# Moving two of the six q and k transposing units of the next pair from the first head to the second

## What was changed

Two of the six units, K2 and Q0, leave the first head of a pair and stand behind the first score tile of the second head. The others move too: K0 and K1 stand one score tile later than before, and so do Q1 and Q2. The units themselves, and the order among them, are as before.

```diff
         for u in range(2):
             a, b, n = score[2 * u], score[2 * u + 1], natural(1 - u)
-            SEQ_A += [a[0], n[0], a[1], n[1], a[2], n[2], a[3], n[3], a[4]]
-            SEQ_A += [b[0], n[4], b[1], n[5], b[2], b[3], b[4]]
+            SEQ_A += [a[0], a[1], n[0], a[2], n[1], a[3], a[4]]
+            SEQ_A += [b[0], n[2], n[3], b[1], n[4], b[2], n[5], b[3], b[4]]
```

## The program it belongs to

```python
def _attn_ref(q, k, v, s):                       # q, k, v: (4, 8, 576, 64)
    scores = scale * np.matmul(q, k.transpose(0, 1, 3, 2))
    cum = np.cumsum(np.maximum(s, 0.0), axis=-1)
    bias = -(cum[:, :, :, None] - cum[:, :, None, :])
    scores = np.where(causal, -1e9, scores + np.minimum(bias, 0.0))
    scores = scores - np.max(scores, axis=-1, keepdims=True)
    attn = np.exp(scores)
    attn = attn / (np.sum(attn, axis=-1, keepdims=True) + 1e-09)
    return np.matmul(attn, v)

def reference(**kwargs):
    x = _attn_ref(...)          # first attention stage: where the change acts
    x = _moe_ref(x, ...)        # token mixing, then relu(u @ w_ch1) @ w_ch2
    return _moe2_ref(x, ...)    # a second attention, four experts behind a gate
```

## The kernel as it stood

| | |
|---|---|
| time, median of 3 runs | 940.49 us (938.48 to 942.21) |
| the profiled execution: time, span | 935.41 us, 933.6 us |
| granted clock of TensorE, mean | 0.996 |
| busy over the span: PE, DVE, ACT, POOL | 94%, 51%, 48%, 25% |
| the chain that ended last | PE 86%, issue 7%, DVE 4%, ACT 3% |

### Its profile

How to read it: one execution, slowest core, us unless ns; L and a number is a source line. 1 busy time by engine, 2 the same in 40 slices (tenths; PEclk the granted TensorE clock), 3 DMA queues, 4 the chain that set the end, 5 groups by cost and what they waited for, 6 DMA issues and landing times.

```text
span 933.6 us, 16925 instructions
## 1 busy us (share of the span) xinstructions
PE 878.3 (94%) x5229; PEld 741.7 (79%) x5229; DVE 477.8 (51%) x1245; ACT 449.7 (48%) x1154; POOL 232.7 (25%) x305
## 2 busy tenths in 40 slices
PE   7998998999989999999999999999999899999987
PEld 4777777777777788888888888888999787888965
DVE  6787887888878643221131113111334657465564
ACT  4787777777777433211111112111133667676665
POOL 3534536354433100000000000000002628163421
PEclk9999999999999999999999999999999899999999
DMA  8655555565411232300000000000001111212122
GB/s 198 159 129 153 151 136 147 129 157 141 114 44 32 91 113 90 91 1 1 1 0 1 1 1 1 0 1 1 1 1 26 26 40 40 84 44 72 32 72 68
DMA packets 94384, 60.42 MB, mean 65 GB/s; under 512 B 68214, under 2 KB 76636, under 8 KB 94332
## 3 DMA queue, kind: packets, MB, share of 16 engines
q1 hardware_dynamic: 93132, 59.44, 23.8%
q10 hardware_dynamic: 1200, 0.30, 0.1%
HBM read 41.24 MB, written 4.91 MB: 49 GB/s over the span
## 4 chain that ended last, share of the span: by engine, by line
PE 86%; issue 7%; DVE 4%; ACT 3%; DVEq 0%; ACTq 0%
PE slot L925 11%; PE slot L926 11%; PE slot L927 11%; PE ptp L969 9%; PE ptp L925 7%; PE ptp L926 7%; PE ptp L927 7%; PE O L999 6%; PE slot L949 5%; PE slot L950 4%; PE slot L1058 2%; PE ptp L983 1%; PE slot L953 1%; PE slot L1095 1%; PE slot L1063 1%
## 5 line engine op out<-in xcount | busy, mean ns | idle before, releaser
L1466 ACT ACTIVATE hhi<-ptp 128x512 fp32r<-128x512 f32 (+1 forms) x80 | 44.4, 555 | 317.4 <-PE ptp L927 317.4
L1793 DVE SCALAR_TENSOR_TENSOR hlo<-ptp,hhi 128x512 fp32r<-128x512 f32 (+1 forms) x80 | 51.0, 638 | 277.4 <-ACT hhi L1466 277.4
L1296 ACT ACTIVATE Pb<-biased,row_min 64x576 f32<-64x576 f32 (+4 forms) x240 | 144.9, 604 | 78.6 <-DVE row_min L1581 76.7
L969 PE MATMUL ptp<-identf,Pb 128*128 128x128 f32 (+1 forms) x720 | 113.4, 266 | 33.2 <-issue 31.2
L1592 DVE TENSOR_TENSOR PTlo<-ptp,PThi 128x320 fp32r<-128x320 f32 (+4 forms) x240 | 116.3, 485 | 21.0 <-ACT PThi L1309 15.9
L925 PE MATMUL slot<-hhi,w2hi 128*128 128x512 f32 (+1 forms) x320 | 117.8, 368 | 0.3 <-DVE hlo L1793 0.3
L927 PE MATMUL slot<-hhi,w2lo 128*128 128x512 f32 (+1 forms) x320 | 117.7, 368 | 0.0
L927 PE MATMUL ptp<-uhi,w1lo 128*128 128x512 f32 (+1 forms) x320 | 117.7, 368 | 0.0
L925 PE MATMUL ptp<-uhi,w1hi 128*128 128x512 f32 (+1 forms) x320 | 117.7, 368 | 0.0
L926 PE MATMUL ptp<-ulo,w1hi 128*128 128x512 f32 (+1 forms) x320 | 117.7, 368 | 0.0
L926 PE MATMUL slot<-hlo,w2hi 128*128 128x512 f32 (+1 forms) x320 | 117.7, 368 | 0.0
(11 more groups left out here) (186 smaller groups left out, 1766.7 us busy)
## 6 DMA issues: line engine op xcount, KB each, us to landing
KX<-QK SPq DMA_DIRECT2D x46, 288.0 KB, 3.8
ncum<-neg_cum SPq DMA_DIRECT2D x32, 288.0 KB, 3.8
norm<-factors SPq DMA_DIRECT2D x46, 144.0 KB, 3.1
qkn<-in_q SPq DMA_DIRECT2D x32, 128.0 KB, 3.1
vn<-in_v SPq DMA_DIRECT2D x32, 128.0 KB, 2.9
w1raw<-in_moe_w_ch SPq DMA_DIRECT2D x16, 256.0 KB, 2.8
w2raw<-in_moe_w_ch SPq DMA_DIRECT2D x16, 256.0 KB, 3.1
out<-osb SPq DMA_DIRECT2D x16, 256.0 KB, 2.1
```

Source lines behind the costliest of these rows:

```text
L969: last = pe.transpose(ptp[n % 2][:, j * w:(j + 1) * w], Pb[i][0:w, j * P:(j + 1) * P], identf[0:w, 0:w])
L1296: act.activation(Pb[i][0:w, 0:n], biased[0:w, m % 2, 0:n], ACT.Exp, bias=row_min[0:w, m % 10:m % 10 + 1], scale=-1.0, accum_out=row_sum[u] ...
L1793: dve.scalar_tensor_tensor(out=hlo[f % 2][:, 0:n], in0=hidden_bank(c, f), scalar=0.0, in1=hhi[f % 2][:, 0:n], op0=ALU.max, op1=ALU.subtrac ...
```

## Measured

The edit cost 1.6% of the run time.

The changed kernel took 954.27 us, median of 4 runs (951.61 to 956.32), against 939.5 us for the kernel before (median of 4 runs, 938.48 to 942.21). The ratio is 1.0156, with a 95% interval of 1.0123 to 1.0189: about 1.6% slower, or 0.9 us for each of the 16 pairs.

A forecast was written before the change was run, and what follows sets the result against it. It took TensorE to bound the first head and a transpose-and-copy chain the second. A 0.5 us loss minus a 0.3 us gain gave about +0.2 us a pair, times 16, +3 us: 944 us, range 932 to 955.

The forecast's parts named there:

- slower as the likeliest case: Whole kernel: slower by over 0.5%, chance 0.42, against 0.31 for within 0.5% and 0.27 for faster by over 0.5%.
- the eviction of Q1: Second head, VectorE: 0.68 us of work moves behind the third tile's addition, ahead of the low half TensorE waits for.
- No work is added; the second head has about 1.1 us idle and is bound by a chain: Second head: TensorE idles about 1.1 us; probabilities are transposed, copied in halves by ScalarE and VectorE, then the bank is reused.
- Of the 0.6 us only about 0.3 us is won in the first head: First head: removing K2 and Q0 frees 0.6 us of TensorE, but only about 0.3 us is won.
- K1's eviction in a dense stretch of VectorE: First head: K1's eviction moves behind the fourth tile into busy VectorE time, limiting the 0.6 us win to about 0.3.
- The second head's late transpose comes 0.5 us later: Second head: the transpose waiting for the low half comes 0.5 us later, through Q1's eviction and partly later first scores.
- the delay of the first scores behind K2 and Q0: Second head: the first scores behind these two units come 0.3 us later, part of the transpose's 0.5 us delay.
- The strongest way to the other side: Second head: idle TensorE takes the moved units and VectorE's slack the evictions, winning 0.5 us a pair, 932 us.
- KX and the bias row go out about 2.6 us later and still land in time: Both go out some 2.6 us later, yet land before the next pair's first tile at about 193.4 us.

## Afterwards

### Why the prediction was right in its direction and too small in its size

The prediction said 944 us with a range of 932 to 955, slower as the likeliest case; the measured median was 954.27 us, 0.7 us inside the range's upper edge. Its sum was +0.2 us a pair, +3 us in all; the traces show +0.88 us a pair, and the times +14.8 us. The direction was forecast, but the sum came mainly from a cause (the eviction of Q1) that turned out to be a side matter, so that the time still lies in the range is in good part luck.

**The main cause.** The two units K2 and Q0 were taken from where their TensorE time was cheap and put where it is paid in full. In the first head of a pair, between 60 and 275 us, with 0.6 us less for TensorE to do it still took 8.29 us (8.25 before): its pace is set in the main by the alternation with VectorE and ScalarE, and in the pair read above idle time of 0.68 us stood ahead of its fifth tile's probability transpose. In the second head the units stand between the first two score tiles, ahead of scores that had been ready only 0.27 us before VectorE took them; that step grew from 1.85 to 2.40 us. VectorE's waits ahead of the bias addition, for scores and for ScalarE together, grew from 24.4 to 30.5 us between 60 and 250 us. Two kinds of run show it. Moving K2 and Q0 alone, with the other units at their places, took 954.31 us, 1.4% over the kernel before. Cutting nearly 0.4 us out of the transposes of these two units lowered the changed kernel from 1.6% to 0.8% over the kernel before, and its step from 2.40 to 2.02 us, the whole of what was cut; in the kernel before the same cut changed the time by -0.2% (-0.5% to +0.1%), and its pair by 0.24 us in the trace.

**"No work is added; the second head has about 1.1 us idle and is bound by a chain": right, but not carried through.** The same was true of the first head, which looked full at 8.10 us busy of 8.40. Full and bound by TensorE are not the same: its units filled idle time that would otherwise have stood there as waits.

**"Of the 0.6 us only about 0.3 us is won in the first head": too large.** It won nothing (+0.04 us). When Q0 no longer stood between the fourth and fifth tiles, that step lost 0.38 us and the next gained 0.58. The reason given, K1's eviction in a dense stretch of VectorE, is not needed for that: with K2 and Q0 moved alone and K1 evicted at its old place the first head won nothing either, and took 8.54 us. What K1's later eviction costs in the changed kernel is not shown.

**"The second head's late transpose comes 0.5 us later": the size was off, and so was its reason.** The second head grew by 0.84 us. The first part, 0.55 us, is the step with K2 and Q0. The second, 0.34 us, is the step in which Q2 now stands; the idle time later in the head did not pay for it, since the next step still took 1.83 us (1.88 before) behind Q1's eviction. That eviction, which the prediction had as the main reason, is a smaller one. The wait ahead of the late transpose did not grow (0.21 us in the pair read, 0.34 before, where it ended behind the small addition that follows the low half, at 192.63 us); a wait of 0.33 us for the bank that Q1's eviction frees came in ahead of the fifth tile's scores. With Q1 evicted ahead of the third tile in the changed kernel, the time was 950.97 us, so that 1.15% of 1.56% remained. The wait it caused was partly replaced by others, at the end of the second head and in the first.

**The terms that were mis-sized** are thus two, and by the same amount. The sum had -0.3 us for the first head and +0.5 for the second; the steps show +0.04 and +0.84, 0.34 us more in each. Inside the second term, the delay of the first scores behind K2 and Q0 had been put at 0.3 us. For the units alone that was right: they take 0.68 us up to the scores where Q1 took 0.35. The other 0.22 us of the step's 0.55 came in ahead of the units, and why is open. What failed is that the delay was treated as part of the late transpose, as if the idle time of the second head could take the rest. TensorE works through its instructions in order, and the 0.34 us of idle time nearest to the units stands ahead of them, at 194.70 us, not behind. The Trainium skill says the same of the order (PSUM — Partial Sum Buffer, "Engine vs sequencer instructions": matmuls start and complete in program order), and this trace agrees: in the changed kernel the units start behind that wait, at 195.22 us in the pair read and likewise in every pair between 60 and 275 us.

**"The strongest way to the other side: the idle 1.1 us takes up the units, 932 us": fell.** TensorE's idle time ahead of the probability transposes was 13.0 us before and 13.6 us after, over the same 190 us. What idle time the second head lost (1.1 to 0.9 us) the first head gained, and more (0.3 to 0.8 us).

**"KX and the bias row go out about 2.6 us later and still land in time": right.** Counted from the second head's first scores the bias row is issued 2.8 us later (4.9 us behind them in place of 2.1), and no wait of the changed kernel from 60 to 250 us is put down to either. The room is small: in the changed kernel with K0 and K1 back at their places VectorE twice waited for the bias row, 2.0 us in all. A nearer limit was missed: the input of the units. With Q1 and Q2 alone one tile later in the kernel before, TensorE waited for GpSimd's `cut` in 10 pairs, 3.2 us in all, and for the inverted row sums 11.9 us, and the kernel took 963.15 us. The later place of K0 in the change avoids this: with K0 and K1 put back in the changed kernel the waits for the row sums were there (11.5 us; 0.4 in the changed kernel), and it took 960.89 us.

What stays open is where the 0.22 us ahead of the units comes from, and why the second head, with Q1 evicted early, gives back only 0.31 us of 0.84 and the first head then grows by 0.14 us; that chain through VectorE and ScalarE was read, not tested.

### What to carry to other kernels

Filler work on an in-order engine is priced by the wait that follows it, not by the engine's busy share of the stretch: where the next wait ends on another engine's schedule, the filler costs less than its time (here 0.24 us of nearly 0.4 by the trace, and 0.2% or nothing by the timed runs), and where the next instruction is one that another engine is already waiting for, it is paid in full. Before moving filler into a stretch with idle time, see whether the idle time stands behind the new place in program order, and whether its end moves along with the work that is being delayed. A stretch that looks full may be full because its fillers hide waits; taking them out brings the waits back.

### What the runs showed that was not expected

The spacing of the units is close to a cycle of three engines. From the transposing of Q2 GpSimd needs 1.25 and 2.94 us for `cut`. With Q1 and Q2 one score tile later, and all work the same, the kernel before became 2.2% slower; with K0 and K1 one tile earlier the changed kernel went from 1.6% to 2.4% over the kernel before.

A part of these two differences is clock. TensorE's granted clock fell to 0.50, half speed, for 3.4 us every two to four pairs in the profiled runs of these two variants, and a pair with such a stretch took 1 to 2 us more than one without; at full clock the changed kernel with K0 and K1 put back took 17.7 us a pair in the mean, against 17.42. In the kernel before and in the changed one no such stretch fell between 60 and 275 us, so that the 0.88 us a pair between them is no matter of the clock.

Over the whole execution the half-speed stretches fell at different places from run to run: the granted clock of whole runs was 0.985 to 0.996 in the kernel before and 0.983 to 0.992 in the changed one. In the profiled changed run one of them stood in the stage behind attention (granted clock 0.66 from 320 to 330 us, with TensorE busy for 9.35 of 10 us), and the profiled runs therefore differ by 20.9 us in span where the medians differ by 14.8.
